# A filler tile that grows by 64 bytes, so that h lies at a multiple of 128 bytes

**Profiler page.** One profiled execution on the slowest core, in us unless ns is written; L12 is line 12 of the kernel. 1 busy time (PEld: TensorE's weight loads), 2 busy tenths in 40 slices (PEclk: granted clock), 3 DMA queues, 4 the chain that ended last, 5 costly groups with the idle time before them and its releaser, 6 DMA issues.

```text
span 619.5 us, 10867 instructions
## 1 busy us (share of the span) xinstructions
PE 608.8 (98%) x3990; PEld 568.5 (92%) x3990; DVE 420.6 (68%) x843; ACT 323.4 (52%) x622; POOL 170.2 (27%) x223
## 2 busy tenths in 40 slices
PE   7989999999999999999999999999999999999997
PEld 7679999999999998888888899999999989988886
DVE  4687766665643669877776789998544597666643
ACT  5676554445423436555555577766333365555542
POOL 4766221201110322222220745561200222222200
PEclk9999999999999999999999999999999999999999
DMA  9999631432211303222221332224123032222102
GB/s 261 194 244 233 127 81 47 95 95 44 77 53 51 94 4 98 69 69 68 69 69 34 123 118 69 68 69 127 45 76 94 0 95 78 68 69 69 34 2 102
DMA packets 96187, 53.91 MB, mean 87 GB/s; under 512 B 33736, under 2 KB 90312, under 8 KB 95944
## 3 DMA queue, kind: packets, MB, share of 16 engines
q1 hardware_dynamic: 95704, 52.44, 32.6%
q10 hardware_dynamic: 432, 0.79, 0.3%
HBM read 50.07 MB, written 3.15 MB: 86 GB/s over the span
## 4 chain that ended last, share of the span: by engine, by line
PE 96%; ACT 2%; DMA 1%; issue 0%; DVE 0%; POOL 0%; DVEq 0%; POOLq 0%
PE bank L941 11%; PE bank L883 11%; PE bank L943 11%; PE bank L945 11%; PE bank L885 11%; PE bank L884 11%; PE bank L1048 7%; PE bank L1050 7%; PE bank L1049 7%; PE bank L847 2%; PE bank L867 2%; PE bank L817 1%; PE bank L753 1%; ACT kT L1226 1%; PE bank L879 1%; DMA k_rows<-in_k_dram 1%
## 5 line engine op out<-in xcount | busy, mean ns | idle before, releaser
L1729 DVE TENSOR_TENSOR h_lo<-pd,h_hi 128x384 fp32r<-128x384 f32 x112 | 70.7, 633 | 29.3 <-ACT h_hi L1453 13.9
L1050 PE MATMUL bank<-y_hi,h_lo 128*128 128x512 f32 x192 | 75.5, 393 | 0.0
L1048 PE MATMUL bank<-y_hi,h_hi 128*128 128x512 f32 x192 | 75.5, 393 | 0.0
L1049 PE MATMUL bank<-y_lo,h_hi 128*128 128x512 f32 x192 | 75.4, 393 | 0.0
L706 POOL TENSOR_TENSOR ws_raw<-x_raw 128x256 f32<-128x256 f32 x16 | 12.1, 759 | 208.5 <-PE bank L945 126.5
L883 PE MATMUL bank<-h_hi,z_hi 128*128 128x384 f32 x192 | 64.9, 338 | 0.0
L885 PE MATMUL bank<-h_hi,z_lo 128*128 128x384 f32 x192 | 64.5, 336 | 0.0
L884 PE MATMUL bank<-h_lo,z_hi 128*128 128x384 f32 x192 | 64.5, 336 | 0.0
L1307 ACT CAST h_hi<-pd 128x384 fp32r<-128x384 f32 x48 | 24.7, 515 | 48.4 <-DVE pd L1759 36.5
L1437 ACT COPY part<-bank 128x384 f32<-128x384 f32 x48 | 22.9, 477 | 43.3 <-PE bank L945 42.2
L1050 PEld LDWEIGHTS bank<-y_hi,h_lo 128*128 128x128 f32 x192 | 36.0, 188 | 8.2
(11 more groups left out here) (215 smaller groups left out, 1705.6 us busy)
## 6 DMA issues: line engine op xcount, KB each, us to landing
x_raw<-in_moe_w_in_dram SPq DMA_DIRECT2D x32, 256.0 KB, 3.3
y_raw<-in_moe_w_out_dram SPq DMA_DIRECT2D x32, 256.0 KB, 2.7
x_raw<-in_moe_w_gate_dram SPq DMA_DIRECT2D x24, 256.0 KB, 3.3
y_raw<-in_moe_w_val_dram SPq DMA_DIRECT2D x24, 256.0 KB, 3.3
z_raw<-in_moe_w_out_dram SPq DMA_DIRECT2D x16, 384.0 KB, 3.4
k_rows<-in_k_dram SPq DMA_DIRECT2D x8, 384.0 KB, 5.4
qn<-in_q_dram SPq DMA_DIRECT2D x12, 256.0 KB, 6.4
vw_early<-in_v_dram SPq DMA_DIRECT2D x12, 192.0 KB, 6.2
```

Source lines behind the costliest of these rows:

```text
L1048: nc.tensor.matmul(AB[t][:], a_hi, w_hi, start=begins, stop=False, skip_group_check=True)
L1049: nc.tensor.matmul(AB[t][:], a_hi, w_lo, start=False, stop=False, skip_group_check=True)
L1050: last = nc.tensor.matmul(AB[t][:], a_lo, w_hi, start=False, stop=ends, skip_group_check=True)
L1729: nc.vector.tensor_tensor(dst, full, high.bitcast(f32), ALU.subtract).then_inc(done, 1)
```

**Starting point.**

- time, median of 3 runs: 622.16 us (621.85 to 622.24)
- the profiled execution: time: 621.65 us
- its span: 619.5 us
- TensorE matmul busy: 608.8 us, 98%
- TensorE weight load busy: 568.5 us, 92%
- VectorE busy: 420.6 us, 68%
- ScalarE busy: 323.4 us, 52%
- GpSimd busy: 170.2 us, 27%
- granted TensorE clock: 1.00 of full speed

**Reference program.**

```python
def _moe_ref(x, w_gate, w_val, w_out, rms_g):        # 512 -> 1536 -> 512
    rms = np.sqrt(np.mean(x * x, axis=-1, keepdims=True) + 1e-06)
    xn = x / rms * rms_g
    g = xn @ w_gate
    silu = g * (1.0 / (1.0 + np.exp(-g)))
    val = xn @ w_val
    return (silu * val @ w_out).astype(np.float32)

def _moe2_ref(x, w_in, w_out):                       # 512 -> 2048 -> 512
    h = x @ w_in
    g = h - np.tanh(h)
    return (g @ w_out).astype(np.float32)

def reference(**kwargs):
    ...
    attn_out = _attn_ref(**attn_kwargs)
    x = np.ascontiguousarray(attn_out.transpose(0, 2, 1, 3)).reshape(B * S, H * D)
    x = _moe_ref(x=x, **moe_kwargs)
    return _moe2_ref(x=x, **moe2_kwargs)
```

**Patch.** The last filler tile ahead of `h_base` is rounded up to 128 bytes and no longer to 64, and an assertion states that it ends on a multiple of 128. Its length grows by 64 bytes on each partition. No instruction is added, taken away or reordered.

```diff
-        sb("shared", [P, (late_end - late_base + 63) // 64 * 16])
+        sb("shared", [P, (late_end - late_base + 127) // 128 * 32])
+        assert nc.sbuf_base % 128 == 0
 
 
         h_base = nc.sbuf_base
```

**Estimate beforehand.** The prediction took TensorE to bound the kernel, with matmuls carrying 96% of the chain. It put the saving on the path at 0, so 622.16 + 0 = 622.1 us, range 620.9 to 623.2.

**Effect.** The kernel needs nearly the same time, 0.38% more.

| | before | after |
|---|---|---|
| time, median | 622.23 us (10 runs, 621.36 to 622.88) | 624.71 us (10 runs, 622.78 to 625.66) |
| ratio | 1 | 1.0038 (95%: 1.0029 to 1.0047) |
| profiled execution: time, span | 621.65, 619.5 us | 625.66, 623.3 us |
| TensorE matmul busy | 608.8 us | 610.9 us |
| VectorE, ScalarE busy | 420.6, 323.4 us | 421.6, 323.8 us |

The last two lines are sums over TensorE's own starts in the trace: the time until the 700th matmul is followed by the next, and for each down matmul the time to the start of the next one. The kernel is slower by about 2.5 us, and the program is instruction for instruction the same, so two traces can be laid over each other matmul by matmul.

What follows compares the result with a forecast made beforehand.

Steps and rivals of the forecast that it cites:

- The kernel is bound by TensorE: Whole kernel: matmuls carry 96% of the chain of work that ended last, DMA 1% and ScalarE 2%.
- h lay at 64 modulo 128 and everything ahead of it at a multiple of 128: Layout before the change: h_base at 64 modulo 128, late_base and all ahead of it at multiples of 128.
- kn and k_rows go the other way: Early tiles behind vw_early (12,480 bytes): kn and k_rows go from even to odd multiples of 64.
- already compares both placements: Matmuls of 384 columns: 174 ns with ts, xT, us aligned, 173 ns with h at 64 modulo 128; saving 0.
- The other engines show none either: ScalarE's cast of 384 columns: 512 ns into the h region, 515 ns into aligned tq; no gain on the path.
- The sum: Whole kernel: 622.16 + 0 = 622.1 us, within the spread of the runs.
- The head: First microseconds, where inputs land: new places of k_rows or v_rows and qn move about 6 us by at most 0.5.
- The strongest way to the slower side: k_rows lands a fifth slower (about 1.2 us), delaying k's first transposes: 623.4 us; slower by over 0.2% had chance 0.13.

**Why the kernel became slower and the prediction missed it.**

The prediction was 622.1 us, no change; measured were 624.7. The main cause, shown by the runs: TensorE loads weights from one tile while it streams the moving operand from another (weight loads are busy for 92% of the span and matmuls for 98%), and in the down products of the first MLP the moving operand h came to lie 128 bytes beyond the weights z modulo 512, where it had been 64 beyond. Each of those 576 matmuls of 384 columns then takes 176.7 ns on average instead of 174.2 (101.80 against 100.32 us in sum), and TensorE has no slack, so 1.5 of the 2.5 us are this. Moving h and the second weight set alone, with vw_early, kn and k_rows of the attention where they were and v_rows, blk and qn at their old place modulo 128, gave the same 101.80 us and a kernel at 1.0029 of before (1.0020 to 1.0038). Moving the weights of one batch by the same 64 bytes as h gave that batch its old pace back and left the other batch slow. Moving h another 384 bytes, to a multiple of 128 that stands at the same place modulo 512 as the weights, gave 100.39 us and a kernel at 1.0002.

Why the distance has this effect, no run shows, and modulo 512 it isn't the whole rule: in the run that moved the weights of one batch, some weights of the up products came to lie 64 bytes beyond their moving operand, which had not moved. The up products of batch 1 then took 87.89 us in sum instead of 87.39, with stretches at 176.7 ns for each matmul where it had been 173.3; yet a later stretch with the same two tiles ran at 173.1 ns.

Point by point:

- "The kernel is bound by TensorE": right, and it is why 2.5 ns for each matmul show in the time.
- h lay at 64 modulo 128 and everything ahead of it at a multiple of 128: right by the layout. That kn and k_rows go the other way was right as well.
- TensorE's pace "already compares both placements", 174 ns for a matmul with tiles at multiples of 128 and 173 ns with h at 64 modulo 128, so the saving on the path is 0: this is the step that failed. Both paces were read correctly. But they compared one tile's own place, and the pace depends on the pair. The streams compared had weights and moving operand 0 bytes apart modulo 512 (us and ts) and 64 bytes apart (z and h). Neither was the pair that the change makes, 128 apart, so neither row could speak for it. The term that was put at 0 measured +1.5 us.
- "The other engines show none either": right. ScalarE's cast into the h region is at 512 ns in both, into tq at 515 and 516.
- The sum, 622.16 + 0 = 622.1 us: it rounds to 622.2; nothing hangs on it.
- The head, the first microseconds in which the inputs land, moves by at most 0.5 us in either direction: not settled. Moving the early tiles alone measured 1.0011 (1.0002 to 1.0020), so 0.1 to 1.2 us; with the same tiles at the same places modulo 128 and h 384 bytes further on it was 1.0002 (0.9993 to 1.0012).
- The strongest way to the slower side is k_rows landing a fifth slower, 1.2 us: not seen. The median time from issue to landing of the k_rows loads went from 5.4 to 5.6 us, and TensorE's wait for kn, the tile that is filled from k_rows, from 0.2 to 0.4 us. That wait differs much from one profiled kernel to the next: 1.0 us with k_rows left where it was and h moved, 0.4 to 1.8 us in the five kernels with k_rows moved. The one with 1.8 us in its profile has a median time at 1.0002 of before (at most 0.7 us more by its interval), so a cost of 1.2 us isn't there.

The Trainium skill, page "TensorE: Matmul & The Clock Gate", section "Step-by-step: what each phase is for", says that the moving operand and the weight load have a read port each and that loading the next weights takes no read bandwidth from the running matmul. By that rule the distance between the two tiles would not matter; here it does, 173.3 against 176 ns in unbroken runs of matmuls that differ in nothing but the places of the two tiles, and the measurement decides.

What is left, about 1 us of the 2.5 by the medians (0.3 to 1.4 us by the interval of the whole), is open. The profiled execution of the changed kernel has a stall of 1.9 us near 49 us, in the middle of a product, with one packet of TensorE's instructions landing at 49.9 us instead of about 41; the loads of blk were issued 2.6 us earlier than in the profile of before (38.4 against 41.0 us; 38.2 to 42.3 us in the six kernels with the old order of loads, the latest in one with the early tiles moved). Such a stall in some executions could account for the rest and for the wider spread (622.8 to 625.7 us), but no run shows it. Of the four profiled kernels that have the attention's early tiles moved and the loads in their old order, only that one has it. The one with the early tiles moved alone had the same early blk loads and no stall. In the changed kernel with the blk loads held back until about 46 us the profile has no stall, but the time stayed at 624.6 us, as a wait of 0.8 us for GpSimd came in its place. Sending them out earlier in the old layout cost 5 us by holding up k_rows, and the instruction packet wasn't late there. The Trainium skill, page "Runtime: NRT & Kernel Launch", section "Instruction fetch mechanics", has the sequencer fetch its instructions by its own DMA queue in blocks of 16 KiB; the trace agrees, with packets of 16,384 bytes.

**What to carry to other kernels.**

Where TensorE runs back to back with a weight load for each matmul, the places of weights and moving operand to each other are part of the layout: here the same place modulo 512 and a moving operand 64 bytes beyond the weights ran at full pace, and a moving operand 128 bytes beyond them did not. Weights 64 bytes beyond the moving operand were slow in one stretch of a trace and not in another, so a new layout has to be measured and not only computed. Look at the spacing of starts, not at the modelled durations, when a filler changes. To say from a trace that a new placement costs nothing, find a row that has the pair of tiles as they will lie, not one that has each of them somewhere. A filler that "aligns" one tile moves it against all the others that are read with it.

**What the runs showed of the hardware.**

- Pace of matmuls with 384 columns and 128 x 128 weights at a granted clock of 1.00 (2.4 GHz): in the down products 173.3 ns with the moving operand 0 or 64 bytes beyond the weights modulo 512, 176 ns with 128, in a fixed pattern (174, 175, 182, 176, 173). In the up products of batch 1, with ts and some of the weight tiles moved by 64 bytes and xT not, the distance was 448 for some pairs: 176.7 ns in one stretch, 173.1 ns in a later one with the same two tiles, against 173.3 at distance 0. Whether the effect repeats modulo 256 or 512 wasn't tried.
- At a distance of 128 the cost in the down products is the same in both batches (176 ns) and in the four kernels that have it, to 0.01 us in a sum of 101.80 in three of them, though their first 700 matmuls differ by up to 1.7 us.
- The time up to the 700th matmul differs by up to 2.2 us between the six kernels with the order of the loads unchanged, one profiled execution each (66.8 to 69.0 us). The kernel with h at the same place modulo 512 as z had 68.3 us there and yet a median time at 1.0002 of before, so a profile of one execution says little on the first 60 us.
